# Moving the splits of weights and the diagonal's work around the second tile's levels, a first chunk in halves and a last output by thirds

## The edit

The plans get other places: in the first unit the diagonal's sums and own values come later; in the second unit the own products, diagonal and own values move from among the levels to their end; in the third, own products, diagonal and placing follow later too. The low parts of `w_in` are all made before the first unit's chunks (they went on through chunks 1 to 4). Of the eight low parts of `w_out`, five are made by chunk 2 and three at chunks 9, 11 and 13 (they were spread over chunks 1 to 9), and ScalarE makes five high parts early. ScalarE copies queries ahead of the evictions of the same place. The first unit's last level is evicted in two halves by batch, and outputs start after the first. Own values enter the outputs by 12 matmuls with 32 columns of weights in place of 3 with 128. The first hidden chunk is computed in halves of 256 tokens in place of quarters. In the last unit's last chunk all products with the high part of g come first, the three sums are closed one after another, evicted by ScalarE, VectorE and ScalarE, and stored separately.

```diff
@@ -65,7 +65,7 @@
                           "decay y y_out tk tk_out kv state state_place")
-FIRST = Plan(own=(), diag=(18, 20), own_v=(21, 22), place=(), sigmoid=(-6, -5), gated=(-6, -4),
+FIRST = Plan(own=(), diag=(20, 22), own_v=(21, 23), place=(), sigmoid=(-6, -5), gated=(-6, -4),
              copy=(-6, -4, 1, 3, 5, 7, 9, 11, 13, 15, 17, 19), step=(0, 2, 4, 6, 8, 10, 12, 14, 16, 18),
@@ -86,13 +86,14 @@
-SECOND = usual((6, 9, 12, 14, 16), 18, 21, 23, own=(3, 5), diag=(8, 10), own_v=(11, 13), place=(), sigmoid=(-2, -1),
+SECOND = usual((6, 9, 12, 14, 16), 18, 21, 23, own=(9, 11), diag=(17, 18), own_v=(19, 20), place=(), sigmoid=(-2, -1),
                gated=(-1, 1))
 USUAL = usual((2, 5, 8, 11, 13), 16, 19, 21)
-PLANS = [FIRST, SECOND, USUAL._replace(place=(-8, -7, -5, -4))] + [USUAL] * (UNITS - 3)
-W2_SLOTS = (1, 3, 5, 6, 7, 8)
+PLANS = [FIRST, SECOND, USUAL._replace(own=(-11, -10), diag=(-9, -8), place=(-7, -6, -5, -4))] + [USUAL] * (UNITS - 3)
+W2_EARLY = 5
+W2_SLOTS = (8, 10, 12)
@@ -212,6 +213,7 @@
     filled, act_took, dve_took = sem("filled"), sem("act_took"), sem("dve_took")
+    half_took = sem("half_took")
     gates_done, q_gated = sem("gates_done"), sem("q_gated")
@@ -224,6 +226,7 @@
     stored = sem("stored")
+    sum_done, sum_took = sem("sum_done"), [sem(f"sum_took{dm}") for dm in range(KC)]
@@ -303,6 +306,12 @@
             sp.dma_start(out[u], result[:, :, :]).then_inc(stored, 16)
+        def store_last():
+            for dm in range(KC):
+                sp.wait_ge(sum_took[dm], 1)
+                sp.dma_start(out[UNITS - 1][:, dm], result[:, dm, :]).then_inc(stored, 16)
@@ -349,8 +358,11 @@
                 load_x1(u + 2)
-            store(u)
-        sp.wait_ge(stored, 16 * UNITS)
+            if u + 1 < UNITS:
+                store(u)
+            else:
+                store_last()
+        sp.wait_ge(stored, 16 * (UNITS - 1 + KC))
@@ -423,9 +435,12 @@
                 pe.wait_ge(diag_placed, B * (a - PLAIN) + b + 1)
+            if a == 0 and b == 0:
+                pe.wait_ge(half_took, 1)
+            if b == (2 if a == 0 else 0):
+                pe.wait_ge(act_took, a * ACT_A_UNIT + ACT_Y)
             if b == 0:
                 pe.wait_ge(dve_took, a * DVE_A_UNIT + MASKED)
-                pe.wait_ge(act_took, a * ACT_A_UNIT + ACT_Y)
                 pe.wait_ge(v_in, 16 * (a + 1))
@@ -436,9 +451,10 @@
             if a < PLAIN:
-                for kc in range(KC):
-                    v = own_values[:, b * DM + kc * P:b * DM + (kc + 1) * P]
-                    pe.matmul(of(a, i)[:, kc * P:(kc + 1) * P], v, eye[:, :], start=(kc == 0), stop=False)
+                for p in range(PAIRS):
+                    for t in range(3):
+                        c = b * DM + Q * (3 * p + t)
+                        pe.matmul(place(p, t), own_values[:, c:c + Q], eye[:, :], start=(3 * p + t < 4), stop=False)
             if a > 0:
@@ -514,11 +530,11 @@
-            for b in range(B if n == 0 else 1):
-                t = slice(b * P, (b + 1) * P) if n == 0 else slice(0, UT)
+            for g in range(2 if n == 0 else 1):
+                t = slice(2 * g * P, 2 * (g + 1) * P) if n == 0 else slice(0, UT)
                 if c == 0:
-                    pe.wait_ge(x_hi_done, m * B + (b + 1 if n == 0 else B))
-                    pe.wait_ge(x_lo_done, m * B + (b + 1 if n == 0 else B))
+                    pe.wait_ge(x_hi_done, m * B + (2 * g + 2 if n == 0 else B))
+                    pe.wait_ge(x_lo_done, m * B + (2 * g + 2 if n == 0 else B))
                 for kc in range(KC):
@@ -572,6 +588,19 @@
             project(chunk2(u, c), c, wo, c == 0, c == FC2 - 1, (UNITS + u) * KC)
+        def project_last(c):
+            n = chunk2(UNITS - 1, c)
+            pe.wait_ge(g_hi_done, n + 1)
+            for dm in range(KC):
+                for part in range(2):
+                    w = wo[c // 2][part][:, c % 2, dm * P:(dm + 1) * P]
+                    pe.matmul(acc[dm][:, :], w, g_hi[:, c % RING], start=False, stop=False)
+            pe.wait_ge(g_lo_done, n + 1)
+            for dm in range(KC):
+                w = wo[c // 2][0][:, c % 2, dm * P:(dm + 1) * P]
+                pe.matmul(acc[dm][:, :], w, g_lo[:, c % RING], start=False, stop=True).then_inc(sum_done, 1)
@@ -597,8 +626,9 @@
                     project1(UNITS - 1, c - LAG + FC1)
-        for c in range(FC2 - LAG, FC2):
+        for c in range(FC2 - LAG, FC2 - 1):
             project2(UNITS - 1, c)
+        project_last(FC2 - 1)
@@ -670,6 +700,21 @@
+        def take_last_first(g):
+            act.wait_ge(filled, fill(0, Y0))
+            act.wait_ge(dve_took, MASKED)
+            for e in range(2):
+                t = bank[fill(0, LAST0 + e) % 3]
+                for par in range(2):
+                    last = act.copy(group(scores, g)[rows(0), par::2, e, HALF:P],
+                                    t[rows(par), g * BP // 4 * HALF:(g + 1) * BP // 4 * HALF
+                                      ].rearrange("p (x t) -> p x t", t=HALF))
+                if g == 1:
+                    last.then_inc(act_took, 1)
+            if g == 0:
+                last.then_inc(half_took, 1)
         def take_keys(a, b):
@@ -693,16 +738,21 @@
                 sigmoid(a, g)
+            for s in placed(PLANS[a].copy, h):
+                copy_right(a, s)
             for g in placed(PLANS[a].block_take, h):
...
             if h == PLANS[a].last_take:
-                for e in range(2):
-                    take_last(a, e)
-            for s in placed(PLANS[a].copy, h):
-                copy_right(a, s)
+                for i in range(2):
+                    if a == 0:
+                        take_last_first(i)
+                    else:
+                        take_last(a, i)
             for b in placed(PLANS[a].y_out, h):
+                if a == 0:
+                    split_w2(b)
                 split_y(a, b)
@@ -781,9 +831,8 @@
                 split_w1(h // 2 - 3)
-            if h in (26, 28):
-                split_w2((h - 26) // 2)
-            if h == 29:
+            if h == 26:
+                split_w2(W2_EARLY - 1)
                 split_w1(W1N - 1)
@@ -798,7 +847,7 @@
                 if m == 0 and c in W2_SLOTS:
-                    split_w2(2 + W2_SLOTS.index(c))
+                    split_w2(W2_EARLY + W2_SLOTS.index(c))
                 if m == UNITS - 1:
@@ -821,7 +870,10 @@
                 split_g2(u, c)
-        take_out(UNITS - 1)
+        act.wait_ge(stored, 16 * (UNITS - 1))
+        for dm in (0, 2):
+            act.wait_ge(sum_done, dm + 1)
+            act.copy(result[:, dm, :], acc[dm][:, :]).then_inc(sum_took[dm], 1)
@@ -834,6 +886,9 @@
             dve.wait_ge(kt_in[g], 16)
+            if g == 0:
+                dve.wait_ge(k_scaled, COPIES)
             t = tok_group(q_tok, g)
@@ -987,7 +1042,8 @@
             if h == 27:
-                split_w2(0)
+                for i in range(2):
+                    split_w2(i)
         for m in range(UNITS):
@@ -997,10 +1053,10 @@
                     attention(a, place)
-                if m == 0 and c == 1:
-                    split_w2(1)
+                if m == 0 and c < W2_EARLY - 2:
+                    split_w2(c + 2)
                 if m == 0 and c - 1 in W2_SLOTS:
-                    split_w2(2 + W2_SLOTS.index(c - 1))
+                    split_w2(W2_EARLY + W2_SLOTS.index(c - 1))
                 if m == UNITS - 1:
@@ -1014,6 +1070,9 @@
                     split_x1(u + 1)
+        dve.wait_ge(stored, 16 * (UNITS - 1))
+        dve.wait_ge(sum_done, 2)
+        dve.tensor_copy(result[:, 1, :], acc[1][:, :]).then_inc(sum_took[1], 1)
@@ -1089,8 +1148,8 @@
                 split_w1(0)
-            elif 25 <= h < 28:
-                split_w1(h - 24)
+            elif 24 <= h < 24 + W1N - 1:
+                split_w1(h - 23)
         for m in range(UNITS):
@@ -1099,8 +1158,6 @@
                     attention(a, place)
-                if m == 0 and 1 <= c < W1N - 3:
-                    split_w1(c + 3)
                 if m == UNITS - 1 and 2 <= c < 2 + WBN:
```

## What the kernel has to compute

```python
# q, k, v, f_logit: (4, 8, 768, 48) = batch, heads, tokens, head width
f = 1.0 / (1.0 + np.exp(-f_logit))
for t in range(S):
    state = f[:, :, t, :, None] * state + np.einsum('bhd,bhe->bhde', k[:, :, t], v[:, :, t])
    y[:, :, t] = np.einsum('bhd,bhde->bhe', q[:, :, t], state)
x = y.transpose(0, 2, 1, 3).reshape(3072, 384)
h = x @ w_in                                            # 384 -> 2048
g = where(h >= 1, h, where(h <= -1, 0, (h + 1) ** 2 / 4))
x = g @ w_out                                           # 2048 -> 384
g = x @ w_gate                                          # 384 -> 1536
out = (g * sigmoid(g) * (x @ w_val)) @ w2_out           # 1536 -> 384
```

## The kernel as it stood

| measure | before |
|---|---|
| median of 3 runs | 1038.78 us (1038.64 to 1040.95) |
| the profiled execution's time | 1038.0 us |
| its span | 1036.2 us |
| TensorE matmuls busy | 1000.8 us (97%) |
| VectorE busy | 486.2 us (47%) |
| ScalarE busy | 467.9 us (45%) |
| GpSimd busy | 427.7 us (41%) |
| chain that ended last | TensorE 89%, VectorE 3%, issue 3%, GpSimd 3%, DMA 1% |

### Profiler output for the unedited kernel

The page is one execution under the profiler, slowest core; times in us unless marked ns, Lnnn a source line. Parts: engine busy times, 40 slices in busy tenths (PEclk is TensorE's granted clock), DMA queues, the critical chain, the costliest instruction groups (busy, mean ns, idle before and its releaser), DMA issues.

```text
span 1036.2 us, 19675 instructions
## 1 busy us (share of the span) xinstructions
PE 1000.8 (97%) x8151; PEld 832.0 (80%) x8151; DVE 486.2 (47%) x614; ACT 467.9 (45%) x848; POOL 427.7 (41%) x360
## 2 busy tenths in 40 slices
PE   4797899999999999999999999999999999999997
PEld 4686688888888888888888888888888888888886
DVE  7779747844854775495356422223222222232221
ACT  5764657658666765867355322222222222221211
POOL 7768634752764575275256211211122112211221
PEclk9998999999999999999999999999999999999999
DMA  9531015005003301300531010010100100000000
GB/s 360 211 127 62 1 50 206 2 13 213 32 2 115 141 2 40 126 32 2 184 124 61 1 62 0 1 62 1 45 17 1 61 1 1 31 1 0 31 1 31
DMA packets 17369, 63.53 MB, mean 61 GB/s; under 512 B 1920, under 2 KB 2176, under 8 KB 16512
## 3 DMA queue, kind: packets, MB, share of 16 engines
q1 hardware_dynamic: 17280, 62.27, 16.6%
HBM read 52.82 MB, written 9.44 MB: 60 GB/s over the span
## 4 chain that ended last, share of the span: by engine, by line
PE 89%; DVE 3%; issue 3%; POOL 3%; DMA 1%; ACT 0%; SPq 0%; POOLq 0%; ACTq 0%; DVEq 0%
PE acc L539 11%; PE acc L541 11%; PE acc L540 11%; PE bank L565 7%; PE bank L567 7%; PE bank L566 7%; PE hid L525 6%; PE hid L527 6%; PE hid L526 6%; PE bank L389 5%; PE hid L565 2%; PE hid L567 2%; PE hid L566 2%; DVE scores L894 2%; PE bank L446 1%
## 5 line engine op out<-in xcount | busy, mean ns | idle before, releaser
L1082 POOL TENSOR_TENSOR g_lo<-prod,g_hi 128x512 fp32r<-128x512 f32 x72 | 93.0, 1292 | 347.5 <-ACT g_hi L775 347.5
L1075 POOL TENSOR_TENSOR g_lo<-act_tmp,g_hi 128x512 fp32r<-128x512 f32 x96 | 128.5, 1339 | 173.2 <-ACT g_hi L736 173.2
L977 DVE TENSOR_TENSOR sig<-sig,bank 128x512 f32<-128x512 f32 x72 | 49.5, 688 | 275.4 <-ACT sig L769 275.4
L775 ACT CAST g_hi<-prod 128x512 fp32r<-128x512 f32 x72 | 44.7, 621 | 248.1 <-PE acc L541 248.1
L1040 POOL TENSOR_TENSOR keys<-keys,gates 128x512 f32<-128x512 f32 x82 | 108.8, 1328 | 73.2 <-PE bank L389 47.0
L525 PE MATMUL hid<-x_hi,win_hi 128*128 128x512 f32 (+1 forms) x297 | 118.9, 400 | 6.3 <-DVE act_tmp L965 6.3
L539 PE MATMUL acc<-g_hi,wout_hi 128*128 128x512 f32 x288 | 115.2, 400 | 2.1 <-POOL g_lo L1075 2.1
L527 PE MATMUL hid<-x_hi,win_lo 128*128 128x512 f32 (+1 forms) x297 | 115.3, 388 | 0.0
L526 PE MATMUL hid<-x_lo,win_hi 128*128 128x512 f32 (+1 forms) x297 | 115.2, 388 | 0.0
L540 PE MATMUL acc<-g_lo,wout_hi 128*128 128x512 f32 x288 | 112.8, 392 | 0.0
L541 PE MATMUL acc<-g_hi,wout_lo 128*128 128x512 f32 x288 | 112.7, 391 | 0.0
(11 more groups left out here) (90 smaller groups left out, 1869.1 us busy)
## 6 DMA issues: line engine op xcount, KB each, us to landing
gates<-in_f_dram SPq DMA_DIRECT2D x12, 512.0 KB, 5.5
queries<-in_q_dram SPq DMA_DIRECT2D x12, 512.0 KB, 4.9
keys<-in_k_dram SPq DMA_DIRECT2D x12, 512.0 KB, 4.8
values<-in_v_tok_dram SPq DMA_DIRECT2D x6, 1024.0 KB, 7.9
q_tok<-in_q_tok_dram SPq DMA_DIRECT2D x12, 384.0 KB, 8.2
k_tok<-in_k_tok_dram SPq DMA_DIRECT2D x12, 384.0 KB, 8.7
x_dram<-x_out SPq DMA_DIRECT2D x6, 768.0 KB, 3.2
x_raw<-x_dram SPq DMA_DIRECT2D x6, 768.0 KB, 5.6
```

Of the source, the lines that this page charges most:

```text
L1075: pool.tensor_tensor(g_lo[:, c % RING, :], act_tmp[:, 2 + c % 2, :], g_hi[:, c % RING, :].bitcast(F32), ALU.subtract).then_inc(g_lo_done, 1)
```

## Forecast, written ahead of the run

TensorE sets the end, idle almost only from 75 to 125 us and in the tail, with VectorE full in that stretch. Gains of 8 + 1.5 + 1.5 + 1.8 = 12.8 us give 1026.0 us, range 1020.5 to 1032.

## Measured

Run time went down by 0.76%.

The changed kernel takes 1030.99 us (1029.49 to 1032.86, five runs) where the one before takes 1038.78; the ratio is 0.9924, with a 95% interval of 0.9907 to 0.9942. That is 7.9 us less by the ratio. The profiled execution took 1030.99 us, its span 1029.2 us against 1036.2.

What follows compares the result with a forecast made beforehand.

Steps and rivals of the forecast that it cites:

- Levels: 75 to 125 us: 10.6 us idle plus 3.9 us lost to the granted clock; 8 of 14.5 us come back.
- only moves to the end of the same stretch: 75 to 125 us: some of VectorE's work leaves the levels but stays in the stretch; no size of its own.
- First tile and handover: First unit up to the first hidden chunk: 1.5 us from halves, about 1.5 us from earlier copies and half eviction.
- the halved first chunk: First chunk's narrow matmuls, 54.73 to 58.81 us: halves need half, less a wait for the last quarter; 1.5 us.
- the earlier copies and half eviction: First unit: earlier copies and the half eviction ahead of the outputs give about 1.5 us more.
- The end: Tail: copies on two engines, staggered last sums and stores by thirds in place of three copies and one store; 1.8 us.
- The way to be slower: Late second-unit diagonal, own values and token reload: GpSimd held, TensorE waits about 8 us twice; about 1043 us, slower 0.04.

Runs made afterwards that it cites:

- the handover mended: Changed kernel with the first unit's diagonal as before, gates loaded ahead of the tokens, own values by 3 wide matmuls in place of 12: 1029.03 us, 0.9901.
- the first of these runs: Changed kernel with only the first unit's diagonal put back where it was before, without the wait for GpSimd's scaling of keys: 1028.55 us, 0.9896.

## Looking back

### Why the forecast held, and which of its terms were wrong

**The outcome.** Forecast were 12.8 us less (1026.0, range 1020.5 to 1032); measured were 7.9 less (1030.99). The direction was right, but the time lies 1 us inside the slow end of a wide range, and it is there because the levels gave 2.5 us more than forecast while the handover gave 8.1 less: the sum held by its width, not term by term. The main cause of the gain is among the second tile's levels, where VectorE is the full engine. From hidden chunk 1 to the second tile's last level but one (the "whole level") the kernel before needs 60.65 us and the changed one 50.15. In this stretch TensorE waited 10.7 us before (6.3 for `act_tmp`, VectorE's part of a hidden chunk, 2.3 for ScalarE's copy of queries, 2.1 for GpSimd's low part of g) and 1.4 after; the other 1.2 us are shorter busy time at a granted clock of 0.97 in place of 0.94. The splits of weights that left the stretch and the diagonal that went to its end carry it: with the second and third tiles' plans put back alone the stretch took 55.1 us and the kernel 1035.86, with the low parts of w_out put back alone 55.4 us and 1034.29, with those of w_in put back alone 53.4 us and 1034.67. These three losses add up to more than the gain (13.5 against 10.5 us), so they overlap. The copies of queries ahead of the evictions, for which 2.3 us of wait are gone, were put back in no run, so their share is not shown.

**Levels: 8 of 14.5 us were forecast, 10.5 came.** The mechanism was right and its size a little low. From 75 to 125 us the granted clock did rise to 1.00 (the 2.4 GHz level) with the idle time gone (2.9 us in place of 10.6), as the sum had counted. The levels would have shown about 1.6 us more, had not the first chunk behind the idle handover run at a granted clock of 0.56 (an estimate from 3.82 us for work that took 2.25). That some work "only moves to the end of the same stretch" was taken as a discount. The end of the stretch has more room: own values and sums there cost TensorE far less than among the levels, by 5 us (55.1 against 50.15 for the stretch).

**First tile and handover: 3 us of gain were forecast, 5.1 us of loss came.** This is the step that failed, and it has the wrong sign. "First own product" here is VectorE's product of queries and keys for the diagonal; its sums and own values follow. The forecast counted the halved first chunk (1.5 us) and the earlier copies and half eviction (1.5 us), and left out the line that puts the first own product behind GpSimd's last scaling of keys. In the traces it moves from 36.96 to 42.64 us. Two things follow. The second pair of own values ends at 53.4 us and TensorE waits 3.42 us for it. And the second tile's tokens, whose buffers the sums free, are issued at 50.24 us in place of 42.95, with the gates behind them in the same queue (53.07 in place of 46.89): TensorE waits 4.51 us at the turned keys, the second tile's keys that it transposes, where it waited for nothing before. With the gates moved ahead of the tokens alone, that wait fell to 0.53 us and the kernel took 1029.18 us; with the first tile's diagonal put back alone (that line and its later places together) both waits were gone and it took 1028.55 us. Counted from the first tile's whole level, chunk 1 starts after 22.1 us in the kernel before, 27.2 in the changed one, 24.2 with the gates moved and 22.9 with the diagonal back. Of the two gains that were counted, the shorter first chunk is in the trace (2.5 us in place of 4.1) but lost in the wait behind it, and the earlier copies and half eviction are not seen: from the last level's first matmul to the first output it takes 4.17 us where it took 4.25. The late diagonal had a gain of its own that nobody counted, since GpSimd then scales the keys undisturbed (two in 2.10 us in place of 3.25): the last level follows the level ahead of it after 3.5 to 4.3 us in the seven traces with the late diagonal, and after 4.6 in the seven with the early one.

**The halves gained nothing.** With the first chunk in quarters again the kernel took 1030.54 us, no different from the changed one: the time went into the wait for the turned keys, which was 1.51 us with quarters and 4.51 and 3.29 us in two traces with halves.

**What the handover is worth.** Even with the handover mended so that TensorE began chunk 1 at 59.67 us, 5.9 us earlier, the kernel took 1029.03 us. That is about 2 us for a lead of 5.9. TensorE then waited 2.5 us for VectorE's `act_tmp` at chunk 2, where the changed kernel waits 0.2 in the whole stretch. VectorE's first clamp stands behind two splits of weights and a gating of queries, and had moved by only 2.6 us; from it to the whole level eight traces with these levels needed 48.9 to 52.4 us, wherever TensorE stood.

**The end: 1.8 us were forecast.** The trace has 1.9 us from ScalarE's last cast to the end (9.71 and 7.80). With the end changed alone in the kernel before, the trace shows 1.5 us and the time 1038.49 us against 1039.39, which its interval doesn't separate from no change. So the term is borne out by the traces, not by the times.

**The way to be slower**, at about 1043 us, was a late reload of tokens that would hold GpSimd ahead of the low parts of g. The reload of the tokens was indeed where the loss lay, but for the second tile's gates queued behind it and through ScalarE, not for the third tile's products through GpSimd. Its price, two waits of 8 us for the low parts of g, came from no row; from 115 to 300 us the changed kernel has one such wait, of 1.2 us. Had the levels not gained, the fault at the handover would by estimate have made the kernel about 3 us slower (5.1 less 1.9).

**Left open.** Why TensorE stands for 1.5 to 2.2 us within the fourth output when own values are added by narrow matmuls and the diagonal is early was not settled; it has no semaphore to wait for there. The traces' instruction packets, in the last section, point to the fetch of its instructions, but no run moved that alone. The intervals of the runs around 1029 us also leave open which of those kernels is best.

### What to carry to other kernels

Before work on one engine is put off, follow what its end releases: buffers, and every load that stands behind that reload in the same queue. A small product delayed by 5.7 us here held back the tokens of the next tile by 7.3 us and its gates by 6.2. When a later stretch is bound by another engine, look also at when that engine gets its first piece (here VectorE's first clamp), since a part of TensorE's lead is given back: 2.5 of 5.9 us. And work of a full engine is best put where that engine has slack, ahead of its full stretch or at its end: the second tile's diagonal at the end of the levels, with the third tile's work moved along, was worth 5.0 us of the stretch, while first splits of weights put behind the first clamp, into the full stretch, changed nothing (1028.84 against 1029.29 us).

### What the runs showed of the hardware

**VectorE and GpSimd slow each other.** Two instructions of own values took 1.0 us (four in 2.04) while GpSimd had only two small products of gates to do and then stood, and 3.15 us beside its row of splits; own products of the same shape took 1.04 us beside an almost idle GpSimd and 2.58 us beside the splits:

```profile
36.96 1.04 DVE L838 TENSOR_TENSOR q_tok<-q_tok,k_tok 128x768 f32<-128x768 f32 x1
...
42.84 2.04 DVE L857 TENSOR_TENSOR own_values<-values,diag 128x384 f32<-128x384 f32 x4
```

These are the kernel before; the changed one has:

```profile
46.64 2.58 DVE L893 TENSOR_TENSOR q_tok<-q_tok,k_tok 128x768 f32<-128x768 f32 x1
49.26 0.95 DVE L899 TENSOR_REDUCE diag<-q_tok 128x16 f32<-128x768 f32 x1
50.25 3.15 DVE L912 TENSOR_TENSOR own_values<-values,diag 128x384 f32<-128x384 f32 x2
```

The sum between them keeps its 0.95 us beside the same splits. The other way round, two scalings of keys on GpSimd took 3.25 us with an own product and queries of VectorE beside them (from 39.61 us, before) and 2.10 us without (from 40.41 us, after). The Trainium skill says in "SBUF — State Buffer", section "SBUF: two separate sides", that VectorE with two inputs in SBUF and a GpSimd instruction that reads SBUF take a port pair in turn, each for its whole instruction; the same page, section "Who interferes with whom", holds that a tensor_reduce does not contend on trn2. The rows agree in both points.

**A wait without a semaphore.** Three kernels with the early diagonal and narrow matmuls had TensorE idle for 2.15, 1.55 and 1.71 us after the same 18 matmuls of the fourth output, while the loads for the second tile ran (DMA share 0.95, 0.84 and 0.89 from 50 to 55 us). With 3 wide matmuls in place of 12 it was gone, beside the same loads (0.99). The Trainium skill says in "Runtime: NRT & Kernel Launch", section "Instruction fetch mechanics", that each engine's instructions are fetched in blocks by a DMA queue of its own, at a cost that is mostly hidden. The traces agree that there is such a queue, and they time it. In the first of these runs one queue brings 66 packets, of 16 KB each, where TensorE has 16,915 instructions, 256 for each packet (queue, kind: packets, MB, share):

```profile
q8 instruction: 66, 1.08, 0.4%
```

In the three traces one of its packets starts at 55.73, 55.17 and 55.56 us, 0.15 to 0.74 us ahead of the idle time, and TensorE goes on 2.30, 2.29 and 2.28 us after that start. So equal a distance speaks for a late block, where the narrow matmuls use up instructions faster (192 of them from 50 to 55 us in the first run, 111 matmuls in the run with wide ones). No run changed the fetch alone, so this is argued and not shown.

**The granted clock after idle time.** In the changed kernel TensorE stands for 4.51 us up to 65.19 us, and from 65.60 to 69.50 us the granted clock is 0.56, near the lower of its two levels (1.2 GHz): matmuls with 512 columns start 0.43 us apart in place of 0.23. In the kernel before, without idle time there, the same matmuls run at 1.00.

**Scatter of the first microseconds.** In the twelve traces of the changed kernel and its edits the code up to the first tile's last matmuls of the five narrow levels is the same, and these start between 34.1 and 37.0 us. A part of those 3 us stays in the total. It is why a change of 1 us, like that at the end, can be read better from the distance of two marks in a trace than from medians; such distances scatter by about 1 us in their turn (50.15 and 51.00 us for the same stretch of the same kernel).
